# One level of Strassen's scheme for the first layer of two fused MLPs

## The chip, the cores and the metric

The kernel runs on one core of one Trainium2 chip. The core has TensorE (PE in the profile; its weight loads are PEld), VectorE (DVE), ScalarE (ACT), GpSimd (POOL) and SyncE (SP), each with an instruction queue of its own that it works through in order. They wait for each other by semaphores. Tiles are kept in SBUF, matmuls write to the eight PSUM banks, and data comes from and goes to DRAM by DMA, here issued by SP alone. The metric is the device time of one execution in microseconds (us); less is better.

## What is computed

Attention in two forms (full resolution within a narrow band, and on averages of four positions), and behind it two MLPs on 2304 tokens of width 512:

```python
def _attn_ref(q, k, v):            # 4 x 8 heads x 576 positions x 64, factor = 4
    q_d, k_d, v_d = (t.reshape(B, H, Sd, factor, D).mean(axis=3) for t in (q, k, v))
    out_up = np.repeat(sm_attn(q_d, k_d, v_d), factor, axis=2)
    scores = np.where(np.abs(pos[:, None] - pos[None, :]) < factor, scale * q @ k.T, -1e9)
    return out_up + softmax(scores) @ v

def _moe_ref(x, w_in, w_out):      # w_in 512 x 2048, w_out 2048 x 512
    h = x @ w_in
    return (h - np.tanh(h)) @ w_out

def _moe2_ref(x, w_gate, w_val, w_out):   # 512 x 1536, 512 x 1536, 1536 x 512
    gate = 1.0 / (1.0 + np.exp(-(x @ w_gate)))
    return gate * (x @ w_val) @ w_out
```

(The first function is shortened.) Matmuls take fp32 numbers as a high and a low part in the type fp32r, and add three products: high x high, low x high, high x low.

## The kernel before

The program is written engine by engine, with semaphores placed by hand; each engine's code is its order.

**Attention** runs over 16 units (two heads and 576 positions each). In each, PE makes scores and transposes, ACT exponentials, DVE maxima, denominators and the sum written to `x_all`, POOL scales rows (`normalise`) and sums v (`value_sums`). SP loads q, k and v two units ahead. In two of the units, each of ACT (`high_part`), POOL and DVE (`low_part`) also handles one or two weight slots of 512 columns.

**First phase** (`first_tile`, six tiles of 384 tokens): 16 chunks j of 128 of the 2048 columns. `hidden(s, j)` is 12 matmuls (L537: four slices of 128 of the depth, three products each) into one of four banks, ACT takes tanh (L752), DVE subtracts it (L988), copies the high part (L992) and makes the low part (L994), and `mix(s, j)` adds 12 matmuls (L556) into four banks that are kept over all 16 chunks and copied to `x_all` at the end of the tile (L770).

**Second phase** (`second_tile`, six tiles): 12 chunks; `gate_val(t, c)` is 24 matmuls (L600), ACT takes the sigmoid (L789), DVE makes the product and its parts (L1027, L1033, L1035), `project(t, c)` is nine matmuls of 512 columns (L618) into three kept banks. ACT copies these to `out_rows` and SP stores them.

Every weight is loaded from DRAM once, split once, and stays in its slot in SBUF (`w_slot`): the first ones in attention, most in the first tile, those of the second MLP at the end of the first phase.

## Time and profile before

| | |
|---|---|
| device time, median of three runs | 1015.34 us (1013.96 to 1016.18) |
| profiled execution: span, first to last instruction | 1013.6 us (its own device time isn't listed) |
| PE busy, matmuls | 985.9 us, 97%, 5936 matmuls |
| DVE, ACT, POOL busy | 443.5, 271.2, 138.2 us |
| moved by DMA | 42.3 MB |
| granted TensorE clock, mean | 0.995 of 2.4 GHz |

The span divides into attention up to some 160 us, the first phase up to 559 us and the second phase from there. A busy PE in the page isn't PE at its peak: what counts is how many matmuls there are and at what distance they follow. The page's digits show each engine's busy share in 40 slices of the span.

### The profile page before, as it was taken

How to read it: one execution, taken by the hardware profiler on the slowest of the kernel's cores; microseconds unless marked ns; L12 is line 12 of the kernel's file. 1: busy time of each engine (PE TensorE's matmuls, PEld its weight loads, DVE VectorE, ACT ScalarE, POOL GpSimd, SP SyncE). 2: the span in 40 equal slices, each digit the busy share in tenths (PEclk: the TensorE clock that was granted, in tenths of full speed). 3: DMA queues.
4: the chain of work that ended last, by engine and by line, in shares of the span. 5: the costliest groups of instructions: out<-in, count | busy, mean ns of one | idle time of the engine just before them, and what ended most of it. 6: DMA issues, size and time to landing. Idle time of an engine off the chain costs nothing.

```text
span 1013.6 us, 15938 instructions
## 1 busy us (share of the span) xinstructions
PE 985.9 (97%) x5936; PEld 939.1 (93%) x5936; DVE 443.5 (44%) x959; ACT 271.2 (27%) x826; POOL 138.2 (14%) x167
## 2 busy tenths in 40 slices
PE   8888889999999999999999999999999999999998
PEld 6777778999999999999999999999999999999997
DVE  7899998544343343333456422223223223223222
ACT  5777775331121121211244301101101001002001
POOL 4666666310000000000022100000000000000000
PEclk9899999999999999999999999999999999999999
DMA  5555439000000000000043200000000000000000
GB/s 155 147 144 143 125 99 320 1 1 1 1 1 0 0 0 0 0 0 0 2 131 131 79 1 1 32 1 1 31 0 6 25 0 19 13 0 31 0 0 31
DMA packets 30267, 42.31 MB, mean 42 GB/s; under 512 B 2592, under 2 KB 12832, under 8 KB 30240
## 3 DMA queue, kind: packets, MB, share of 16 engines
q1 hardware_dynamic: 30240, 41.95, 13.7%
q8 instruction: 16, 0.26, 0.1%
q14 instruction: 11, 0.09, 0.0%
HBM read 37.22 MB, written 4.72 MB: 41 GB/s over the span
## 4 chain that ended last, share of the span: by engine, by line
PE 85%; DVE 7%; issue 4%; ACT 2%; DMA 1%; POOL 0%; DVEq 0%; SPq 0%
PE bank L600 30%; PE bank L537 20%; PE bank L556 20%; PE bank L618 15%; ACT prob L654 2%; DVE row_max L841 1%; DVE row_den L857 1%; DVE neg_max L831 1%; DVE neg_max L848 1%; DVE row_max L824 1%; DVE qk_down L817 1%; DMA w_loaded<-in_moe_w_in_dram 1%; DVE x_all L892 0%; DVE row_max L839 0%; DVE row_inv L862 0%
## 5 line engine op out<-in xcount | busy, mean ns | idle before, releaser
L600 PE MATMUL bank<-x_parts,w_slot 128*128 128x384 f32 x1728 | 311.8, 335 | 0.0
L600 PEld LDWEIGHTS bank<-x_parts,w_slot 128*128 128x128 f32 x1728 | 303.0, 188 | 5.7
L537 PE MATMUL bank<-x_parts,w_slot 128*128 128x384 f32 x1152 | 215.2, 336 | 0.0
L556 PE MATMUL bank<-g_parts,w_slot 128*128 128x384 f32 x1152 | 213.2, 334 | 0.0
L537 PEld LDWEIGHTS bank<-x_parts,w_slot 128*128 128x128 f32 x1152 | 201.9, 189 | 0.2 <-issue 0.2
L556 PEld LDWEIGHTS bank<-g_parts,w_slot 128*128 128x128 f32 x1152 | 200.9, 188 | 0.0
L1027 DVE TENSOR_TENSOR g_full<-bank,g_full 128x384 f32<-128x384 f32 x72 | 40.2, 558 | 314.4 <-PE bank L600 314.1
L618 PE MATMUL bank<-w_slot,g_parts 128*128 128x512 f32 x648 | 160.5, 393 | 0.0
L618 PEld LDWEIGHTS bank<-w_slot,g_parts 128*128 128x128 f32 x648 | 120.6, 188 | 22.5
L789 ACT ACTIVATE g_full<-bank 128x384 f32<-128x384 f32 x72 | 35.4, 492 | 370.6 <-PE bank L600 370.6
L752 ACT ACTIVATE g_full<-bank 128x384 f32<-128x384 f32 x96 | 47.3, 492 | 274.4 <-PE bank L537 264.8
L988 DVE TENSOR_TENSOR g_full<-bank,g_full 128x384 f32<-128x384 f32 x96 | 53.5, 557 | 125.4 <-ACT g_full L752 125.1
L384 POOL TENSOR_TENSOR w_slot<-w_loaded,w_slot 128x512 fp32r<-128x512 f32 x28 | 37.2, 1330 | 380.5 <-ACT w_slot L680 380.4
L992 DVE CAST g_parts<-g_full 128x384 fp32r<-128x384 f32 x96 | 39.6, 413 | 87.7 <-PE bank L556 86.9
L994 DVE TENSOR_TENSOR g_parts<-g_full,g_parts 128x384 fp32r<-128x384 f32 x96 | 53.6, 559 | 3.3
L367 POOL TENSOR_TENSOR prob<-prob,row_inv 128x512 f32<-128x512 f32 (+1 forms) x64 | 47.3, 739 | 52.4 <-DVE row_inv L862 52.4
L654 ACT ACTIVATE prob<-bank,neg_max 128x128 f32<-128x128 f32 x128 | 45.0, 376 | 14.0 <-DVE neg_max L831 13.8
L680 ACT ACTIVATE w_slot<-w_loaded 128x512 fp32r<-128x512 f32 x68 | 40.5, 630 | 7.0 <-DMA w_loaded<-in_moe_w_out_dram 3.0
L1035 DVE TENSOR_TENSOR g_parts<-g_full,g_parts 128x384 fp32r<-128x384 f32 x72 | 40.2, 559 | 2.5
L430 PEld LDWEIGHTS bank<-qk_t 128*128 128x128 f32 x256 | 35.9, 203 | 1.5
L430 PE MATMUL bank<-qk_t 128*128 128x128 f32 x256 | 35.9, 286 | 0.0
L900 DVE TENSOR_TENSOR w_slot<-w_loaded,w_slot 128x512 fp32r<-128x512 f32 x40 | 32.4, 834 | 6.0 <-ACT w_slot L680 6.0
(71 smaller groups left out, 652.0 us busy)
## 6 DMA issues: line engine op xcount, KB each, us to landing
w_loaded<-in_moe_w_out_dram SPq DMA_DIRECT2D x28, 256.0 KB, 4.2
v_win<-in_v_dram SPq DMA_DIRECT2D x16, 320.0 KB, 4.2
qk_t<-in_k_dram SPq DMA_DIRECT2D x16, 288.0 KB, 4.4
qk_t<-in_q_dram SPq DMA_DIRECT2D x32, 144.0 KB, 4.6
v_four<-in_v_dram SPq DMA_DIRECT2D x16, 288.0 KB
out_dram<-out_rows SPq DMA_DIRECT2D x18, 256.0 KB, 2.1
w_loaded<-in_moe_w_in_dram SPq DMA_DIRECT2D x16, 256.0 KB, 4.6
w_loaded<-in_moe_w_gate_dram SPq DMA_DIRECT2D x12, 256.0 KB, 2.7
```

The source lines that it names most:

```text
L367: return pool.tensor_tensor(view, view, inv.unsqueeze(2).broadcast_to([view.shape[0], n, width]), ALU.mult)
L430: mm = pe.matmul(bk[:, i * P:(i + 1) * P], qk_t[:, par, hh, at], qk_t[:, par, 2, at], start=False, stop=(i == FULL - 1))
L537: mm = pe.matmul(bk[:, 0:T1], w[:, kk, :], x1_parts[:, part, kk, :], start=(kk == 0 and a == 0), stop=(kk == KC - 1 and a == 2))
L556: mm = pe.matmul(bank[B_ACC1 + m][:, 0:T1], w[:, m * P:(m + 1) * P], g1_parts[:, j % GB, part, :], start=(j == 0 and a == 0), stop=(j == N ...
L600: mm = pe.matmul(bank[base + c % 2][:, 0:T2], w[:, kk, :], x2_parts[:, part, kk, :], start=(kk == 0 and a == 0), stop=(kk == KC - 1 and a ...
L618: mm = pe.matmul(bank[B_ACC2 + tb][:, :], g2_parts[:, c % 2, part, tb * P:(tb + 1) * P], w, start=(c == 0 and a == 0), stop=(c == NC2 - 1 ...
L654: act.activation(prob[:, hh * NB + i, :], bank[B_S + hh][:, i * P:(i + 1) * P], ACT.Exp, bias=neg_max[:, c:c + 1], scale=SCALE, accum_out= ...
L680: act.activation(high, loaded, ACT.Copy).then_inc(s_whi, 1)
L752: act.activation(g1_full[:, j % 2, :], bank[B_H + j % HB][:, 0:T1], ACT.Tanh).then_inc(s_tanh, 1)
L988: dve.tensor_tensor(full, bank[B_H + j % HB][:, 0:T1], full, ALU.subtract).then_inc(s_g, 1)
L994: dve.tensor_tensor(parts[:, 1, :], full, parts[:, 0, :].bitcast(F32), ALU.subtract).then_inc(s_glo, 1)
L1027: dve.tensor_tensor(full, bank[B_VAL + c % 2][:, 0:T2], full, ALU.mult).then_inc(s_prod, 1)
```

## The change

The first layer of both MLPs is made by one level of Strassen's scheme (in Winograd's form). A quad is 768 tokens by 256 columns, and the depth of 512 is halved: two times two times two blocks. Instead of eight block products it takes seven, of sums and differences of blocks; each is six matmuls (`product`: two slices of the depth, three products). The last layer of each MLP is not changed in its number of matmuls.

- *Activations*: POOL makes three sums and one more (`x_sums`, `x_last_sum`), partly in place of the blocks in `x_all`; ACT and DVE make seven high and seven low parts of 768 elements (`x_high`, `x_low`) once per super tile of 768 tokens.
- *Weights*: for each quad, SP loads four raw blocks into one of two `stage` tiles, POOL makes three more sums and a difference (`weight_sums`), ACT the high part and POOL the low part of all seven (`weight_high`, `weight_low`, 1792 elements). Plain weights of the last layers go through `mid_raw` (`plain_high`, `plain_low`, 1024 elements). Since the seven parts of all weights do not fit in SBUF, each is stored to DRAM once prepared (`keep_first`, `keep_second`) and reloaded when used again (`load_win`, `load_mid`, `load_pair`, `load_wout`): 1.84 MB for a prepared first-layer weight, 1.05 MB for a plain one. Of in, three are prepared in attention, the rest in quads 1 to 5; gate, val and the second out in quads 6 to 23.
- *Sums of products* stay in PSUM banks A, B, C (one set for each of two quads in turn; for gate and val one set each): some products are accumulated onto a bank that ACT has copied (`copy_c`) and DVE adds the other (`add_c`).
- *Last layers*: no bank is kept over the chunks. Two banks take eight blocks of six matmuls per quad (`next_block`) or six of 512 columns (`row_block`), and DVE adds each to `x_all` (`add_block`, `add_rows`), also in the second phase, from where SP stores the result.
- All loops are written out.

The first phase is 24 quads in three rounds of eight (n = 0 to 23), the second 18 quads (m = 0 to 17) in three rounds of six. On PE the blocks of earlier quads stand between the products:

```python
            def first_quad(n):                      # PE
                first_product(n, 1)
                next_block(n - 2, 4)
                first_product(n, 7)
                next_block(n - 2, 5)
                first_product(n, 6)                 # waits for copy_c(n, C11)
                next_block(n - 2, 6)
                first_product(n, 2)
                next_block(n - 2, 7)
                first_product(n, 5)
                next_block(n - 1, 0)
                first_product(n, 4)
                next_block(n - 1, 1)
                first_product(n, 3)
                next_block(n - 1, 2)
                next_block(n - 1, 3)
```

The core of the diff:

```diff
+            def keep_first(n):
+                sl = win_slot(n)
+                sp.wait_ge(s_wlo, n + 1)
+                sp.dma_start(kept_in[n], flat_f32(win[sl][:, :, :, :, :])).then_inc(s_kept[sl], 16)
+                load_stage(n + 2)
+                sp.wait_ge(s_mlo, n + 1)
+                sp.dma_start(kept_mid[n], flat_f32(mid[n % 2][:, :, :, :])).then_inc(s_keptm[n % 2], 16)
+                load_plain(n + 1)
...
+            for n in range(N1):
+                if 2 <= n < Q1:
+                    keep_first(n)
+                if Q1 <= n + 1 < N1:
+                    load_win(n + 1)
+                if n >= Q1 - 2:
+                    keep_second(n - Q1 + 2)
+                if n >= Q1:
+                    load_mid(n)
...
+            def weight_sums(su):
+                st = stage[su % 2]
+                pool.wait_ge(s_raw[su % 2], 16 * (su // 2 + 1))
+                pool.tensor_tensor(st[:, 4, :], st[:, 2, :], st[:, 3, :], ALU.add).then_inc(s_wst, 1)
+                pool.tensor_tensor(st[:, 6, :], st[:, 0, :], st[:, 2, :], ALU.subtract).then_inc(s_wst, 1)
+                pool.wait_ge(s_wst, 4 * su + 1)
+                pool.tensor_tensor(st[:, 5, :], st[:, 4, :], st[:, 0, :], ALU.subtract).then_inc(s_wst, 1)
+                pool.wait_ge(s_wst, 4 * su + 3)
+                pool.tensor_tensor(st[:, 2, :], st[:, 1, :], st[:, 5, :], ALU.subtract).then_inc(s_wst, 1)
...
+            for u in range(UNITS):
+                for job in range(4):
+                    normalise(u, job)
+                if u in (2, 5, 8):
+                    weight_sums(u // 3)
+                if u in (3, 6, 9):
+                    weight_low(u // 3 - 1)
+                if u in (4, 10):
+                    plain_low(u // 6)
+                if u == 11:
+                    x_sums(0)
+                value_sums(u)
+            x_last_sum(0)
+            for n in range(N1):
+                if 1 <= n <= Q1 - 3:
+                    weight_sums(n + 2)
+                    weight_low(n + 2)
+                if n == 4:
+                    x_sums(1)
+                if 2 <= n < Q1:
+                    plain_low(n)
+                if n >= Q1 - 2:
+                    c, r = (n - Q1 + 2) // 3, (n - Q1 + 2) % 3
+                    if r < 2:
+                        weight_sums(Q1 + 2 * c + r)
+                        weight_low(Q1 + 2 * c + r)
+                    else:
+                        plain_low(Q1 + c)
...
+            def product(bk, weights, p, first, last):
+                for kk in range(KH):
+                    for a, (w, x) in enumerate(((0, 0), (1, 0), (0, 1))):
+                        mm = pe.matmul(bk[:, 0:T], weights[:, w, p - 1, kk, :], x_op[:, p - 1, x, kk, :], ...)
+                return mm
```

Where the order of instructions bears on the argument, it is shown here engine by engine.

On ACT, in the first phase before, a tile's row of tanh has the weights' high parts between (place: last tile, `g_full` is the tanh of a chunk, `w_slot` a weight slot):

```order
L752 ACTIVATE g_full<-bank 128x384 x5
L680 ACTIVATE w_slot<-w_loaded 128x512 x3
L752 ACTIVATE g_full<-bank 128x384
L680 ACTIVATE w_slot<-w_loaded 128x512 x3
L752 ACTIVATE g_full<-bank 128x384 x2
```

In the changed kernel, ACT's quad 3 (`g_parts` is the high part of the quad before, `c_sum` the three copies, `win` the high part of the weight of quad 5, `c_tanh` the tanh of the four blocks, `mid` the plain high part):

```order
L962 ACTIVATE g_parts_61<-c_sum_63 128x1536
L945 ACTIVATE c_sum_64<-bank 128x384 x3
L909 ACTIVATE win_54<-stage_59 128x1792
L956 ACTIVATE c_tanh<-c_sum_64 128x384 x2
L919 ACTIVATE mid_57<-mid_raw 128x1024
L956 ACTIVATE c_tanh<-c_sum_64 128x384
L956 ACTIVATE c_tanh<-bank 128x384
```

The high part of a weight, now of 1792 elements, stands ahead of the quad's first tanh.

On DVE, in the changed kernel, a quad from the low part of the one before on (L1225 is `add_c`, L1232 `g_tile`, L1254 `add_block`):

```order
L1238 TENSOR_TENSOR g_parts_61<-c_sum_63,g_parts_61 128x1536
L1254 TENSOR_TENSOR x_all<-bank,x_all 128x384 x3
L1225 TENSOR_TENSOR c_sum_64<-bank,c_sum_64 128x384
L1254 TENSOR_TENSOR x_all<-bank,x_all 128x384
L1225 TENSOR_TENSOR c_sum_64<-bank,c_sum_64 128x384
L1232 TENSOR_TENSOR c_sum_64<-c_sum_64,c_tanh 128x384
L1254 TENSOR_TENSOR x_all<-bank,x_all 128x384
L1232 TENSOR_TENSOR c_sum_64<-c_sum_64,c_tanh 128x384
L1225 TENSOR_TENSOR c_sum_64<-bank,c_sum_64 128x384
L1254 TENSOR_TENSOR x_all<-bank,x_all 128x384
```

The add of a block to `x_all`, which before had no counterpart (the banks were kept), stands behind the subtraction of tanh.

On POOL, before, attention's last unit is followed by nothing but low parts of weight slots:

```order
L360 TENSOR_TENSOR v_four<-v_four 72x2x256
L364 TENSOR_TENSOR v_down<-v_four 72x256
L384 TENSOR_TENSOR w_slot<-w_loaded,w_slot 128x512 x26
```

In the changed kernel, quads 3 and 4 on POOL (`stage` rows are the weight sums, `win` the low part, `mid` the plain low part, L532 to L536 `x_sums`):

```order
L505 TENSOR_TENSOR stage_59<-stage_59 128x256
L510 TENSOR_TENSOR win_54<-stage_59,win_54 128x1792
L516 TENSOR_TENSOR mid_57<-mid_raw,mid_57 128x1024
L500 TENSOR_TENSOR stage_58<-stage_58 128x256
L501 TENSOR_TENSOR stage_58<-stage_58 128x256
L503 TENSOR_TENSOR stage_58<-stage_58 128x256
L505 TENSOR_TENSOR stage_58<-stage_58 128x256
L510 TENSOR_TENSOR win_52<-stage_58,win_52 128x1792
L532 TENSOR_TENSOR x_tmp<-x_all 128x768
L534 TENSOR_TENSOR x_all<-x_all 128x2x384
L536 TENSOR_TENSOR x_tmp<-x_all 128x768
L516 TENSOR_TENSOR mid_56<-mid_raw,mid_56 128x1024
```

POOL's instructions are now up to 3.5 times as wide, and the plain low part stands last in each quad.

## Rows read from the trace of the kernel before

**Rows 1.** The page: busy us per engine; busy tenths in 40 slices

```profile
PE 985.9 (97%) x5936; PEld 939.1 (93%) x5936; DVE 443.5 (44%) x959; ACT 271.2 (27%) x826; POOL 138.2 (14%) x167
PE   8888889999999999999999999999999999999998
DMA  5555439000000000000043200000000000000000
```

**Rows 2.** The chain that ended last: start us, us, what

```profile
226.49 6.24 PE bank L537 x36
...
486.49 6.24 PE bank L556 x36
...
553.05 6.24 PE bank L556 x36
...
709.59 8.35 PE bank L600 x48
720.02 4.18 PE bank L600 x24
...
784.76 8.34 PE bank L600 x48
```

**Rows 3.** Groups by line and shape: count | busy us, mean ns | idle before

```profile
L994 DVE TENSOR_TENSOR g_parts<-g_full,g_parts 128x384 fp32r<-128x384 f32 x96 | 53.6, 559 | 3.3
L988 DVE TENSOR_TENSOR g_full<-bank,g_full 128x384 f32<-128x384 f32 x96 | 53.5, 557 | 125.4 <-ACT g_full L752 125.1
L752 ACT ACTIVATE g_full<-bank 128x384 f32<-128x384 f32 x96 | 47.3, 492 | 274.4 <-PE bank L537 264.8 <-DVE g_parts L994 9.5
L384 POOL TENSOR_TENSOR w_slot<-w_loaded,w_slot 128x512 fp32r<-128x512 f32 x28 | 37.2, 1330 | 380.5 <-ACT w_slot L680 380.4
L364 POOL TENSOR_TENSOR v_down<-v_four 72x256 f32<-72x256 f32 x16 | 11.6, 723 | 2.2
L979 DVE TENSOR_TENSOR x_parts<-x_all,x_parts 128x768 fp32r<-128x768 f32 x12 | 11.0, 955 | 0.4
L741 ACT ACTIVATE x_parts<-x_all 128x1536 fp32r x4 | 6.0, 1492 | 6.7 <-PE bank L600 6.7
```

**Rows 4.** The timeline of POOL and DVE in attention: start us, us, engine, line

```profile
35.97 0.66 POOL L367 TENSOR_TENSOR prob_d<-prob_d,row_inv 72x288 f32<-72x288 f32 x1
36.16 2.25 DVE L900 TENSOR_TENSOR w_slot<-w_loaded,w_slot 128x512 fp32r<-128x512 f32 x1
36.59 1.27 POOL L384 TENSOR_TENSOR w_slot<-w_loaded,w_slot 128x512 fp32r<-128x512 f32 x1
37.82 1.72 POOL L360 TENSOR_TENSOR v_four<-v_four 72x512 f32<-72x512 f32 x1
...
151.46 1.04 POOL L367 TENSOR_TENSOR prob<-prob,row_inv 128x512 f32<-128x512 f32 x1 [1.26 <-DVE row_inv L862]
151.84 0.68 DVE L848 TENSOR_TENSOR neg_max<-row_max,scales 128x3 f32<-128x3 f32 x1
...
169.81 0.68 DVE L900 TENSOR_TENSOR w_slot<-w_loaded,w_slot 128x512 fp32r<-128x512 f32 x1
```

**Rows 5.** Windows of one unit: us, then busy us per engine, clock, DMA, GB/s

```profile
core 0: us, PE busy (x) PEld busy (x) DVE busy (x) ACT busy (x) POOL busy (x), PEclk, DMA share, GB/s
18.90:29.60 10.70, 7.92 (x80) 6.92 (x78) 8.68 (x23) 6.72 (x30) 7.76 (x9) 1.00 0.72 214
29.60:40.60 11.00, 10.30 (x78) 9.55 (x78) 10.55 (x28) 8.29 (x38) 7.76 (x10) 0.69 0.55 159
58.90:68.00 9.10, 7.67 (x78) 6.90 (x78) 8.38 (x25) 6.74 (x34) 6.08 (x8) 1.00 0.55 133
```

**Rows 6.** A window with the DMA engines full; DMA issues with median us to landing

```profile
155.00:160.00 5.00, 5.00 (x27) 4.88 (x28) 2.17 (x6) 2.09 (x7) 4.58 (x6) 0.66 0.98 368
w_loaded<-in_moe_w_out_dram SPq DMA_DIRECT2D x28, 256.0 KB, 4.2
out_dram<-out_rows SPq DMA_DIRECT2D x18, 256.0 KB, 2.1
w_loaded<-in_moe_w_gate_dram SPq DMA_DIRECT2D x12, 256.0 KB, 2.7
```

**Rows 7.** PE's gap at 27 to 30 us, and windows with the clock

```profile
30.22 1.41 PE L480 MATMUL bank<-prob_t,v_win 128*64 128x120 f32 x12 [2.94 <-DVE prob_dt L878]
33.00:34.00 1.00, 1.00 (x7) 0.70 (x5) 0.99 (x2) 1.00 (x8) 0.78 (x1) 0.50 1.09 298
36.00:37.00 1.00, 1.00 (x8) 0.99 (x8) 1.00 (x2) 0.00 (x0) 1.00 (x3) 0.74 0.67 155
```

More of the change, by code:

```diff
@@ L29 @@
 MASKED = -1e30
+ORDER = (1, 7, 6, 2, 5, 4, 3)
+C11, C12, C21, C22 = range(4)
 def wait(eng, sem, value):
-    if not isinstance(value, int) or value > 0:
+    if value > 0:
         eng.wait_ge(sem, value)
@@ L255, in attention_and_mlps @@
[L255 to L260 removed]
+        s_raw = [sem(f"stage_loaded{i}") for i in range(2)]
+        s_rawm = sem("plain_loaded")
+        s_wst = sem("weight_sums")
+        s_whi = sem("weight_high")
+        s_wlo = sem("weight_low")
+        s_mhi = sem("plain_high")
+        s_mlo = sem("plain_low")
+        s_kept = [sem(f"kept_in_stored{i}") for i in range(3)]
@@ L410, in _ @@
+            for s in range(NS + 1, 2 * NS):
+                x_last_sum(s)
+                if s + 1 < 2 * NS:
+                    x_sums(s + 1)
         @block.tensor
@@ L633, in _ @@
+            for tb in range(TB):
+                row_block(N2 - 1, tb)
         @block.scalar
@@ new lines, in copy_c, with tanh @@
+            def copy_c(n, i):
+                a, _, c = (bank[b] for b in B_SUM[n % 2])
+                act.wait_ge(s_p1, 7 * n + position({C11: 1, C22: 7, C21: 6}[i]) + 1)
+                wait(act, s_glo, n - 1)
+                act.activation(c_sum[n % 2][:, i, :], (c if i == C22 else a)[:, 0:T], ACT.Copy).then_inc(s_c, 1)
+            def tanh(n, i):
+                a = bank[B_SUM[n % 2][0]]
+                if i == C12:
+                    act.wait_ge(s_p1, 7 * (n + 1))
+                    src = a[:, 0:T]
+                else:
+                    act.wait_ge(s_a, 3 * n + {C11: 1, C22: 2, C21: 3}[i])
+                    src = c_sum[n % 2][:, i, :]
+                wait(act, s_g, 4 * n)
+                act.activation(c_tanh[:, i, :], src, ACT.Tanh).then_inc(s_th, 1)
@@ new lines, in _, with copy_c2 @@
+            copy_probs(UNITS - 1)
+            copy_c(0, C11)
+            copy_mixed(UNITS - 1)
+            copy_c(0, C22)
+            copy_down(UNITS - 1)
+            x_high(0, 4)
+            x_high(0, 3)
+            first_quad(0, skip=2)
+            for n in range(1, N1):
+                first_quad(n)
+            g_high(N1 - 1)
+            def copy_c2(m, i, v_):
+                a, _, c = (bank[b] for b in B_SUM[v_])
+                act.wait_ge(s_p2, 14 * m + 2 * position({C11: 1, C22: 7, C21: 6}[i]) + v_ + 1)
+                if m < 2:
+                    act.wait_ge(s_glo, N1)
+                else:
+                    act.wait_ge(s_plo, m - 1)
+                dst = (cg_sum, cv_sum)[v_][m % 2][:, i if v_ == 0 else (C11, C21, C22).index(i), :]
+                act.activation(dst, (c if i == C22 else a)[:, 0:T], ACT.Copy).then_inc(s_c2, 1)
@@ L996, in first_tile @@
[L996 to L1008 removed]
+            averages(0, QUERIES)
```

1276 lines of the change are left out of this document (767 added, 509 removed).

## The prediction

> **What bounds the kernel now.** I read the page first: PE is busy 97% of the span, DVE 44%, the DMA engines almost idle after the first seventh [rows 1]. The chain says which PE work it is: from 226 us on it is nothing but matmuls. One first-phase tile follows the next after 553.05 - 486.49 = 66.56 us for 384 matmuls, 173.3 ns each; a second-phase tile takes 75.17 us (709.59 to 784.76), in which 24 gate and val matmuls take 4.18 us, 174.2 ns each [rows 2]. Reckoned back by six tiles from 559.3 us, the dense part starts at 159.9 us. It has no gap: each removed matmul is worth its whole pace, and each wait that the change puts before PE costs in full. Before it lies attention: 16 units of 9.1 us in which DVE is busy 8.4 us, ACT 6.7, POOL 6.1 [rows 5]. There the bound is a chain through DVE and ACT.
>
> **What is removed.** A quad is 768 tokens by 256 columns. Seven products of 6 matmuls replace eight: 24 quads of in save 144 x 173.3 ns = 25.0 us, 18 of gate and val save 216 x 174.2 ns = 37.6 us. Matmul shape and count elsewhere stay, so the pace should. **Sum: -62.6 us.** A full quad is 90 matmuls, 15.6 us (42 product and 48 next-layer ones).
>
> **What has one answer.** DVE's added work lies beside PE: per full quad 15 instructions like L988 at 0.56 us and one of 1536 elements at 1.76 (L994 scaled by columns), 10.2 of 15.6 us; ACT has 7 x 0.49 + 1.49 = 4.9 us [rows 3]. A second-phase quad (23.0 us of PE) needs 11.4 us of DVE and 4.72 MB of reloaded weights, 12.8 us at 368 GB/s [rows 6]: hidden, and so is the bank hand-over, since every bank is read two PE steps (2.1 us and more) before it is needed. What is not hidden is the preparation of weights: POOL sums (4 of 256 elements), ACT high part (1792), POOL low part (1792), store, reload.
>
> **Prices of its steps.** POOL takes 0.72 us for 256 elements [rows 3] and 1.27 us for 512 [rows 4]: 2.15 ns an element, so 2.9 us for four sums, 4.0 us for 1792 elements (4.65 if 1.33 us for 512 is scaled plainly), 2.4 for the 1024 of plain weights, 1.8 for the 768 of one activation sum. ACT: 1792/1536 x 1.49 = 1.7 us. Transfers: 368 GB/s while the engines were full, plus 2 us (a gate load of 256 KB lands in 2.7 us, of which 0.7 is transfer; a store in 2.1) [rows 6]. A prepared in weight (1.84 MB) takes 5.0 us, plain weights 2.85, raw ones (0.52 MB) 1.4.
>
> **The port.** A DVE instruction that reads SBUF only does not run beside one of POOL: L900, 0.68 us alone, took 2.25 us and ended 0.55 us after POOL's L384, though DVE stood there first while POOL's previous one ran; L848 with 3 elements took 0.68 us and ended with POOL's [rows 4]. POOL's longest is 1.7 us now; it becomes 4.0. The Trainium skill ("SBUF — State Buffer", Who interferes with whom) has it that the shared port is held for the whole instruction, and that a DVE instruction with at most one SBUF input, outside the two-port modes, is free of it. By that rule the block adds (PSUM and SBUF) never wait, only those queued behind a subtraction of two SBUF tiles do; if every DVE instruction waited, each heavy quad below would cost about 2 us more.
>
> **Attention, +17 us (6 to 28).** The nearest price: two units with one weight of 512 on each of POOL, ACT and DVE took 10.8 us instead of 9.1 [rows 5], +1.7 for 3.4 us of work. These go: -3.4. Added in POOL's queue behind a unit's scaling, ahead of value_sums: low parts of 4.0 us in units 3, 6, 9, which hold DVE's row work (3.3 each, 10); sums in 2, 5, 8 (1 each, 3); plain low parts in 4 and 10 (1.7 each, 3.4); three activation sums, 5.5 us, in 11 (3.5). Together 43 us of work on POOL and ACT; half of it, as in the two units, would be 21. Two bursts of 3.9 MB (10.7 us) stand ahead of q, k and v loads on the one queue: +3 for both, 0 to 8. Two ACT copies of x leave the end, -2. Lower end: all fits POOL's idle 3 us a unit.
>
> **Start of the first phase, +10 us (6 to 15).** Quad 0 has no blocks of an earlier one to put between its products: the product that waits for the last activation parts (POOL 1.8, ACT 0.9, DVE 0.9 after values of unit 15) starts some 4 us late. Quad 1 waits for copy_c behind g_high of quad 0 (2.4) and for the port (2); quad 2 for the port (1.6).
>
> **Round 1, quads 3 to 5, +30 us (15 to 45): the largest term.** SP loads raw weights of quad n+2 only in keep_first(n), after it has waited for plain_low(n-1) and queued behind it the plain store, the plain load and the store of win n: 3.9 MB, 10.7 + 2 = 12.7 us. Then sums 2.9, high 1.7, low 4.0, plain_low 2.4: a cycle of 23.7 us against 15.6. It bites PE, as ACT stands at weight_high(n+2) ahead of tanh(n, C11), DVE at g_tile(n, C11), behind it add_block(n-1, 0), without which PE's block 2 has no bank. Quad 3: plain_low(2) ends some 15 us into quad 2, which takes 17.2; 15 + 12.7 + 2.9 + 1.7 + 4.0 - 17.2 = 19.1 us (21.5 if POOL's plain_low goes ahead of DVE, as its queued ones do in [rows 4]) is when g_tile may start, and 1.1 us later block 2, due at 13.5: 8 us. Quads 4 and 5: 2 x (23.7 - 15.6) = 16, and x_sums(1) stands in POOL's queue of quad 4 ahead of plain_low: 5.5.
>
> **Quads 6 and 7, +18 us (8 to 25).** In quad 6 POOL does plain_low(6), then sums and low part of the first gate weight; ACT stands at its high part until 19 us into the quad, tanh(C21) behind it, and g_tile(C21) then meets the 4.0 us low part: 8 us. Behind quad 7 the first reloaded win is issued after plain_low(7), with the plain store and plain load ahead of it: 3.4 MB, 9.3 + 2 us, of which 10 fall on PE.
>
> **Rounds 2 and 3, +28 us (12 to 50).** Ten of these sixteen quads store a 1.84 MB weight. High part at 1.4 us after product 5, low part done at 7.1, then store, raw load and load_mid(n): 3.4 MB, 9.3 + 2: mid lands 18.4 us after product 5, its block is due at 15.6. Since a late block delays the product behind it, half of this remains (1.4), and g_tile(C21) at the port adds 1 to 1.7: 2.3 x 9 = 21, with 5 for quad 15 and 2 for quad 23, where DVE has seven activation parts more (6.7 us).
>
> **Phase change and end, +6 us (2 to 12).** The last plain store, load_mid(23) and pair 0 (3.67 MB, 10 + 2 us) stand in a row behind quad 23, covered by 14 blocks (14.6 us): 3. The last six row blocks wait for sigmoid, product, high and low part (4.3 us, covered 2.8): 1.5; 1.5 for activation changes.
>
> **The sum.** 17 + 10 + 30 + 18 + 28 + 6 = 109; 109 - 62.6 = +46; the profiled span 1013.6 becomes 1060. The profiled execution's own time is not listed; the median of the three runs is 1.7 us above its span, so **1062 us**.
>
> **Rivals.** (a) *The queue's transfers run side by side*, so a small load does not wait for the store ahead. For it: no row shows a transfer of 1.8 MB or loads beside stores. Against it: 256 KB land after 4.2 us (median) where many are queued and after 2.7 where three are [rows 6]. Quads 3 to 5 cost 8 instead of 30, rounds 2 and 3 22, the phase change 4: 1032. The Trainium skill ("DMA: Bandwidth & Descriptors", Queues, rings and completion order) says that each engine consumes its descriptors in ring order; the landings agree, and by that rule (a) falls. (b) *The preparation is hidden, and the kernel is faster.* Three quads are prepared in attention; if that lead, DVE's slack of 5 us a quad and the bank pairs absorb the waits, from quad 3 on only 12 us remain (the port, 0.5 us each): 17 + 10 + 6 + 12 - 62.6, 996 us. It decides below (62.6 - 33)/21 = 1.4 us of stall a quad. Against it: 23.7 against 15.6 us. (c) *Stores and loads mixed give 300 GB/s*, and POOL's steps take their upper prices: transfers 3 us longer per cycle in some fourteen quads, less what overlaps, attention at 24: 1092. (d) *The clock.* After 2.94 us without matmuls PE's clock fell from 2.4 to 1.2 GHz for some 7 us [rows 7]. I put this at nothing, since in quads 3 to 7 PE is not the bound. The Trainium skill ("TensorE: Matmul & The Clock Gate", Why this matters for your kernels) warns that idle stretches between bursts lower the clock; if some six long stalls each cost half of such 7 us, 20 us more: 1080.
>
> **How the numbers follow.** Forecast 0.50, (a) 0.12, (b) 0.12, (c) 0.18, (d) 0.08. The range leaves out (b) and the far part of (c): 1015 to 1105. A measurement of this kernel tells 0.2% (2 us) from no change: faster 0.12, same 0.03, slower 0.85.
>
> **What would show it.** Right: PE waits at block 2 of quads 3 to 5 for x_all of DVE, ACT waits at weight_high for POOL, raw weights land some 12 us after plain_low; 173 and 174 ns a matmul; a second phase of about 413 us with hardly a wait; attention ending near 172 us. Wrong: raw weights landing in 4 us, unit length unchanged with a low part in it, or PE above 97% in the first phase.

## The result, and the profile after

The changed kernel takes 1081.82 us (median of four, 1080.85 to 1082.69) where the kernel before took 1015.76 beside it: a ratio of 1.0657, with a 95% interval of 1.0642 to 1.0672. It is 66 us slower. The forecast was 46 us slower, 1062 us, with a range of 1015 to 1105. The direction and the mechanism held. The sum was 20 us short.

The page of the changed kernel, to be held against [rows 1]; busy us, share of the span and instructions, then the span in 40 slices:

```profile
span 1080.2 us, 14974 instructions
PE 962.9 (89%) x5576; PEld 903.4 (84%) x5576; DVE 695.8 (64%) x1123; ACT 421.7 (39%) x996; POOL 338.4 (31%) x277
PE   8777858897867698998899989999999999999997
DVE  8997978665666576677667683544674445645445
POOL 5786766424533652434443331000030000000000
PEclk9998888897878899999999998999999999999999
DMA  5556565033346767786578758455446555464531
```

PE has the 360 matmuls less that the scheme saves, but in slices 7 to 24, the first phase, it is full only in places (digits of 6 to 9): in [rows 1] a row of nines starts at slice 7. From slice 25 on, the second phase, it is full again.

The first product of quad 0 starts at 183.0 us. These windows of the changed kernel are attention's last units, quads 0 to 2, 3 to 5, 6 and 7, 8 to 22, and 23 with the blocks behind it:

```profile
150.00:183.00 33.00, 23.74 (x227) 21.13 (x225) 24.05 (x66) 22.67 (x102) 16.50 (x20) 0.90 0.66 207
183.00:232.70 49.70, 43.10 (x239) 40.91 (x238) 33.51 (x50) 19.82 (x34) 22.91 (x18) 0.90 0.12 48
232.70:310.60 77.90, 56.86 (x272) 54.38 (x271) 46.12 (x49) 22.77 (x31) 34.22 (x21) 0.80 0.42 155
310.60:363.30 52.70, 34.98 (x181) 34.34 (x180) 30.10 (x37) 17.58 (x25) 20.97 (x13) 0.86 0.67 250
363.30:624.10 260.80, 242.95 (x1351) 237.22 (x1352) 182.36 (x247) 100.78 (x144) 111.44 (x63) 0.98 0.72 280
624.10:661.70 37.60, 32.99 (x163) 31.51 (x162) 26.55 (x39) 12.39 (x17) 12.77 (x6) 0.86 0.66 258
```

(The columns are those of [rows 5].) A full quad's 90 matmuls take 15.6 us, so quads 3 to 5 lose 31.1 of 77.9 us, and quads 6 and 7 lose 21.5. What PE waited for from 150 us on, in total, number of times, longest one:

```profile
PE bank L729 <- DVE x_all L1254: 44.8, 20, 10.2
PE bank L661 <- DMA win<-kept_in: 10.4, 1, 10.4
PE bank L594 <- DMA qk_t<-in_q_dram: 6.5, 1, 6.5
PE bank L729 <- DMA mid<-kept_mid: 5.6, 5, 2.1
```

In quads 3 to 5 the engine named first, DVE, is the last link and not the start. Follow quad 4 through five engines of the changed kernel (start us, us, engine, line, tiles, count, idle before and its releaser):

```profile
251.77 2.68 POOL L516 TENSOR_TENSOR mid<-mid_raw,mid 128x1024 fp32r<-128x1024 f32 x1
254.48 0.33 SPq L361 DMA_DIRECT2D kept_mid<-mid  x1
256.33 1.03 SPq L345 DMA_DIRECT2D stage<-in_moe_w_in_dram  x1
266.49 0.74 POOL L500 TENSOR_TENSOR stage<-stage 128x256 f32<-128x256 f32 x1 [12.03 <-DMA stage<-in_moe_w_in_dram]
269.46 1.70 ACT L909 ACTIVATE win<-stage 128x1792 fp32r<-128x1792 f32 x1 [3.72 <-POOL stage L505]
271.24 4.01 POOL L510 TENSOR_TENSOR win<-stage,win 128x1792 fp32r<-128x1792 f32 x1 [1.81 <-ACT win L909]
271.61 4.06 DVE L1232 TENSOR_TENSOR c_sum<-c_sum,c_tanh 128x384 f32<-128x384 f32 x1 [1.63 <-ACT c_tanh L956]
275.59 0.54 DVE L1254 TENSOR_TENSOR x_all<-bank,x_all 128x384 f32<-128x384 f32 x1
276.19 2.29 PE L729 MATMUL bank<-g_parts,mid 128*128 128x384 f32 x6 [2.65 <-DVE x_all L1254]
```

POOL's plain low part ends at 254.45 (251.77 + 2.68), and only then does SP store it and load the next raw weight, which is there 12.0 us later. Behind it stand sums, the high part, the low part, the g tile beside it (4.06 us instead of 0.56), the add that frees a bank, and PE. This is the cycle that the forecast described, with 12.7 us for the transfers.

| stretch | forecast | measured |
|---|---|---|
| matmuls removed | -62.6 | -62.6 |
| attention | +17 (6 to 28) | +27.6 |
| quads 0 to 2 | +10 | +10.9 |
| quads 3 to 5 | +30 | +31.1 |
| quads 6 and 7 | +18 | +21.5 |
| quads 8 to 22, and 23 | +28 | +26.8, and 23 with the next row |
| quad 23 with phase change, end | +6 | +9.6 and +1.7 |
| sum | +46 | +66.6 |

Measured is the time between first products, less 15.6 us a quad (28.1 for quad 23 with the blocks behind it; 7.3, 11.4 and 15.6 for quads 0 to 2, less the 4.5 us that the kernel before loses there). The second phase takes 22.92 us a quad (forecast 23.0) without a gap.

### The profile page after: what moved, and what is told of

It is laid out like the page before. It is cut to its first block, busy times and chain, and to the rows that moved or that the text cites. A ratio compares the mean times of both kernels' runs of the same rounds, so it can differ in the third digit from the quotient of the medians.

```text
span 1080.2 us, 14974 instructions
## 1 busy us (share of the span) xinstructions
PE 962.9 (89%) x5576; PEld 903.4 (84%) x5576; DVE 695.8 (64%) x1123; ACT 421.7 (39%) x996; POOL 338.4 (31%) x277
## 4 chain that ended last, share of the span: by engine, by line
PE 59%; DVE 11%; DMA 10%; POOL 10%; issue 6%; ACT 3%; SPq 2%; POOLq 0%; DVEq 0%; ACTq 0%
PE bank L661 32%; PE bank L833 14%; PE bank L729 9%; DMA mid<-kept_mid 4%; DMA stage<-in_moe_w_in_dram 3%; POOL prep L510 2%; DMA qk_t<-in_q_dram 2%; DVE qk_down L1103 2%; DVE neg_max L1115 2%; DVE c_sum L1232 1%; PE bank L598 1%; POOL mid L516 1%; DVE row_den L1138 1%; DMA win<-kept_in 1%; ACT prob L873 1%
## 5 line engine op out<-in xcount | busy, mean ns | idle before, releaser
L729 PE MATMUL bank<-g_parts,mid 128*128 128x384 f32 x1152 | 244.1, 352 | 52.9 <-DVE x_all L1254 44.8
L661 PE MATMUL bank<-x_op,pair 128*128 128x384 f32 x1512 | 276.5, 335 | 0.0
L661 PEld LDWEIGHTS bank<-x_op,pair 128*128 128x128 f32 x1512 | 265.3, 188 | 7.4
L729 PEld LDWEIGHTS bank<-g_parts,mid 128*128 128x128 f32 x1152 | 212.8, 199 | 63.8 <-DVE x_all L1254 53.1
L661 PE MATMUL bank<-x_op,win 128*128 128x384 f32 x1008 | 210.9, 347 | 15.0 <-DMA win<-kept_in 10.4
L661 PEld LDWEIGHTS bank<-x_op,win 128*128 128x128 f32 x1008 | 186.2, 197 | 16.0 <-DMA win<-kept_in 10.7
L833 PE MATMUL bank<-wout,p_parts 128*128 128x512 f32 x648 | 163.6, 393 | 2.5 <-issue 2.5
L833 PEld LDWEIGHTS bank<-wout,p_parts 128*128 128x128 f32 x648 | 120.3, 188 | 23.4 <-issue 2.9
L1254 DVE TENSOR_TENSOR x_all<-bank,x_all 128x384 f32<-128x384 f32 x168 | 91.7, 552 | 72.4 <-PE bank L729 72.1
L1232 DVE TENSOR_TENSOR c_sum<-c_sum,c_tanh 128x384 f32<-128x384 f32 x72 | 104.4, 1450 | 33.1 <-ACT c_tanh L956 31.7
L544 POOL TENSOR_TENSOR x_all<-x_all,x_tmp 128x768 f32<-128x768 f32 x6 | 11.9, 1984 | 254.5 <-DVE x_op L1167 254.5
L945 ACT ACTIVATE c_sum<-bank 128x384 f32<-128x384 f32 x72 | 34.8, 487 | 71.1 <-PE bank L661 71.1
L1225 DVE TENSOR_TENSOR c_sum<-bank,c_sum 128x384 f32<-128x384 f32 x72 | 40.0, 556 | 21.8 <-PE bank L661 21.6
L1238 DVE TENSOR_TENSOR g_parts<-c_sum,g_parts 128x1536 fp32r<-128x1536 f32 x24 | 44.0, 1835 | 10.3 <-ACT g_parts L962 10.3
L962 ACT ACTIVATE g_parts<-c_sum 128x1536 fp32r<-128x1536 f32 x24 | 35.7, 1486 | 37.6 <-DVE c_sum L1232 37.6
## 6 DMA issues: line engine op xcount, KB each, us to landing
pair<-kept_pair SPq DMA_DIRECT2D x36, 1792.0 KB, 10.6
```

Source lines behind the costliest of these rows:

```text
L661: mm = pe.matmul(bk[:, 0:T], weights[:, w, p - 1, kk, :], x_op[:, p - 1, x, kk, :], start=(first and kk == 0 and a == 0), stop=(last and k ...
L729: mm = pe.matmul(bk[:, 0:T], w[:, wp, f, m * P:(m + 1) * P], g[:, gp, 2 * f + t, :], start=(f == 0 and a == 0), stop=(f == 1 and a == 2))
L833: mm = pe.matmul(bk[:, :], g[:, gp, 2 * f + t, cols], w[:, wp, f, :], start=(f == 0 and a == 0), stop=(f == 1 and a == 2))
L1225: dve.tensor_tensor(dst, src[:, 0:T], dst, ALU.add).then_inc(s_a, 1)
L1232: dve.tensor_tensor(dst, src, c_tanh[:, i, :], ALU.subtract).then_inc(s_g, 1)
L1238: dve.tensor_tensor(g_parts[n % 2][:, 1, :, :], c_sum[n % 2][:, :, :], g_parts[n % 2][:, 0, :, :].bitcast(F32), ALU.subtract).then_inc(s_g ...
```

## Experiments

All ratios are to the kernel before, timed beside them. A table of all of them, with the same stretches in us, stands at the end of the section.

**Raw weights one quad earlier.** Only SP's order changes.

```diff
-                load_stage(n + 2)
+                for su in {0: (2,), 1: (3, 4), 7: ()}.get(n, (n + 3,)):
+                    load_stage(su)
```

> Only the order in SP's program changes: the raw weights are loaded one quad earlier (quad n+3 instead of n+2 in keep_first). Theory A (the load of raw weights stands behind plain_low and three transfers, a cycle of 24 us): quads 3 to 5, which take 25.2, 22.9 and 29.9 us in the changed kernel, fall to about 55 us together, and the whole to about 1060 us from 1081.8. Rival B (POOL's own work and the port set the cycle, the load is hidden): less than 5 us gained.

Measured: 1058.25 us, 1.0428 (1.0403 to 1.0452). Quads 3 to 5 take 52.7 us instead of 77.9, and POOL no longer waits for a raw in weight. Attention became 4 us longer with two raw weights in its second burst. Theory A: the transfer, not POOL, ACT or the port, carried four fifths of the largest term (25.2 of 31.1 us).

**Stores of attention behind its last load.** The stores of weights 0 and 1 leave rounds 2 and 5 of attention; the loads stay.

```diff
-                if r == 2:
-                    keep_first(0)
-                if r == 5:
-                    keep_first(1)
+                if r in (2, 5):
+                    load_stage(r // 3 + 2)
+                    load_plain(r // 3 + 1)
             load_v(ROUNDS - 1, 1)
+            for n in range(2):
+                sp.dma_start(kept_in[n], flat_f32(win[n][:, :, :, :, :])).then_inc(s_kept[n], 16)
+                sp.wait_ge(s_mlo, n + 1)
+                sp.dma_start(kept_mid[n], flat_f32(mid[n][:, :, :, :])).then_inc(s_keptm[n], 16)
```

> The stores of the first two prepared weights go from units 5 and 11 of attention to behind its last load. Theory A (q and k loads queue behind 3.9 MB twice, two units take 16 instead of 10 us): the first product of the first phase begins 9 to 11 us earlier than 183.0 us, the whole about 1071 us. Rival B (POOL's low parts lengthen these two units, the loads are only late because of them): less than 3 us.

Measured: 1069.49 us, 1.0538 (1.052 to 1.0556), and the first product 12 us earlier. Theory A, with 1 us more than its 9 to 11. In the changed kernel SP's queue and the chain of attention show how the second burst got at PE:

```profile
145.31 0.52 SPq L358 DMA_DIRECT2D kept_in<-win  x1
145.87 0.43 SPq L345 DMA_DIRECT2D stage<-in_moe_w_in_dram  x1
146.73 1.90 SPq L361 DMA_DIRECT2D kept_mid<-mid  x1
148.69 1.22 SPq L352 DMA_DIRECT2D mid_raw<-in_moe_w_out_dram  x1
149.95 1.30 SPq L321 DMA_DIRECT2D qk_t<-in_k_dram  x1
151.30 3.17 SPq L324 DMA_DIRECT2D qk_t<-in_q_dram  x2
...
153.15 9.14 DMA qk_t<-in_q_dram
162.33 0.61 PE bank L594
```

Not only do the loads of q land behind the burst (9.14 us): SP itself needs 3.17 us to issue two of them where it needed 1.11 with a shorter queue, and it starts on them some 5 us later than in a unit without a burst.

**Reload of mid ahead of the stores.**

```diff
+                if n >= Q1:
+                    load_mid(n)
                 if n >= Q1 - 2:
                     keep_second(n - Q1 + 2)
-                if n >= Q1:
-                    load_mid(n)
```

> In rounds 2 and 3 the load of the plain weights is issued before the store of the prepared ones, not behind it. Theory A (block 0 of a quad waits for mid behind a 1.84 MB store): PE's waits for mid, 7.6 us in all, go to nothing, and the whole falls by 6 to 9 us to about 1074 us. Rival B (the port between DVE and POOL sets these quads; a late mid only hides it): the waits for mid go, those for DVE's x_all grow, less than 3 us gained.

Measured: 1075.55 us, 1.0598 (1.058 to 1.0616); quads 8 to 22 fall from 260.8 to 255.3 us, quad 23 by 2.8. Theory A.

**The low part in seven pieces.** `weight_low` issues seven POOL instructions of 256 columns instead of one of 1792.

> POOL's low part of 1792 elements is made in seven instructions of 256. Theory A (a DVE instruction with two SBUF inputs waits for the end of POOL's instruction only): DVE's subtraction of tanh, 1.45 us on average in the changed kernel against 0.56 alone, falls to 0.9 or less and the whole by 15 to 25 us, in attention too. Rival B (POOL's queued instructions keep the port): the average stays near 1.45 us and the whole is the same or 5 us longer, since seven short ones take 1 us more than one.

Measured: 1096.29 us, 1.0808 (1.0785 to 1.083), 14.5 us slower than the changed kernel. The time is a miss for both theories. The g tiles (count, busy us, mean ns) show that DVE did get in between, as Theory A had it; first the changed kernel, then this one:

```profile
L1232 DVE TENSOR_TENSOR c_sum<-c_sum,c_tanh 128x384 f32<-128x384 f32 x72 | 104.4, 1450 | 33.1 <-ACT c_tanh L956 31.7
L510 POOL TENSOR_TENSOR prep<-stage,prep 128x1792 fp32r<-128x1792 f32 x12 | 48.6, 4047 | 89.3 <-ACT prep L909 89.3
```

```profile
L1235 DVE TENSOR_TENSOR c_sum<-c_sum,c_tanh 128x384 f32<-128x384 f32 x72 | 51.7, 719 | 53.6 <-ACT c_tanh L959 52.9
L513 POOL TENSOR_TENSOR prep<-stage,prep 128x256 fp32r<-128x256 f32 x84 | 71.3, 885 | 83.7 <-ACT prep L912 83.7
```

But a low part now takes 71.3/12 = 5.9 us instead of 4.05, and quads 8 to 22 take 279.7 us, 18.9 more. PE's waits there say what it was: for DVE's adds they fall from 11.9 us in all to 5.1, and for the reload of mid they grow from 5.6 us (five times) to 23.6. In quad 13, which starts at 449.9, this kernel shows (waits in total, times, longest; then a timeline and a piece of the chain):

```profile
PE bank L732 <- DMA mid<-kept_mid: 23.6, 5, 6.6
446.64 6.76 POOL L513 TENSOR_TENSOR prep<-stage,prep 128x256 fp32r<-128x256 f32 x7 [9.04 <-ACT prep L912]
454.27 0.95 SPq L394 DMA_DIRECT2D mid<-kept_mid  x1
454.27 9.71 DMA mid<-kept_mid
```

SP stores a weight when its low part is done and loads mid behind it. The low part ends 3.5 us into the quad instead of 0.8, and PE waits 4.61 us for mid instead of 0.61. So Theory A was right on DVE, and its gain was more than taken back by the order of transfers. Pieces with mid ahead of the stores weren't tried.

**The three moves together.**

> The three moves of SP's order together: raw weights loaded one quad earlier, the stores of weights 0 and 1 behind attention's last load, and the reload of mid ahead of the stores in each quad. Alone they gave -23.6, -12.3 and -6.3 us against the changed kernel's 1081.8. Theory A (three separate waits, each with its own place: start and quads 3 to 5, attention, quads 8 to 23): they add up, 1081.8 - 42.2 = 1040 us (1036 to 1046). Theory B (they shorten one and the same chain, the queue of transfers, so that the second and third bring less once the first is in): 1050 to 1058 us.

Measured: 1039.68 us, 1.0242 (1.0225 to 1.0259). They add up within the scatter of the runs, Theory A: against the changed kernel 11.4 us in attention, 25.1 in quads 3 to 5 and 5.4 in quads 8 to 22.

**The low part cut to 64 columns**, on top of the three moves (from weight 3 on, but for weight 8). This kernel leaves out most of each low part, so its output isn't the reference's; it gives a price only.

> The kernel with the three moves, and GpSimd's low part of each weight from number 3 on (but for number 8) done on 64 of its 1792 columns, so about 0.3 to 0.4 us in place of 4.05; the low parts that are left out are stale, and the output is not the reference's. Transfers, ScalarE's passes and the sums stay. Theory A (what is left of quads 3 to 22 is the 4 us low part, on GpSimd's chain and against VectorE's g tiles): quads 8 to 22 take 236 to 242 us (from about 255), L1232's mean falls from 1.45 to about 0.8 us, and the kernel comes some 20 us below e5_three, at 1015 to 1025 us. Theory B (it is ScalarE's passes and the transfers): quads 8 to 22 stay at 250 us or more, and the kernel is within 8 us of e5_three.

Measured: 1011.05 us, 0.9964 (0.9951 to 0.9976). Quads 8 to 22 fall from 255.4 to 236.9 us, 18.5 us for ten low parts, and the mean of the 72 g tiles from 1.40 us to:

```profile
L1238 DVE TENSOR_TENSOR c_sum<-c_sum,c_tanh 128x384 f32<-128x384 f32 x72 | 57.7, 802 | 16.0 <-ACT c_tanh L962 15.5
```

Theory A, and 4 us below its range for the kernel: what the order of transfers left over is the low part, 1.85 us for each on average. The shares are uneven. Seven of the ten bring 1.3 us each (a quad of 16.9 us becomes one of 15.6), and 8.8 us lie in quads 16 and 17, behind the quad with the activation parts. So a 4.05 us instruction on an engine that is 31% busy cost PE a third of its length in an ordinary quad. This edit takes away POOL's time and the meeting with the g tile together; the next one keeps POOL's time.

**The same work at another time.** The sums of a weight one quad ahead of its other parts; the high part behind ACT's first copy; so the low part falls where DVE adds out of PSUM. In short:

```diff
 ACT      copy_c(n, C11)
+         weight_high(n + 2)
          copy_c(n, C22)
          copy_c(n, C21)
-         weight_high(n + 2)
 POOL     (quads 1 to 5; the same for gate and val from quad 6 on)
-         weight_sums(n + 2)
          weight_low(n + 2)
+         weight_sums(n + 3)
          plain_low(n)
```

> The same work, in another order on three engines: the four sums of a weight one quad earlier than its high and low part; ScalarE's high part right behind its first copy of a quad (copy_c of C11) instead of behind the third; GpSimd's low part therefore at about 4 to 9 us of a quad, where VectorE adds out of PSUM, instead of beside the four g tiles; SP's order as in the kernel with three moves, with every weight stored as soon as its low part is made. Theory A (what costs in quads 8 to 22 is the meeting of the low part with the g tiles): L1232's mean falls below 1.0 us, quads 8 to 22 take 236 to 244 us, quads 6 and 7 together some 8 us less, the kernel at 1010 to 1025 us. Theory B (VectorE is held up wherever the low part stands, or ScalarE's 1.7 us early in the quad delays the copies that TensorE waits for): quads 8 to 22 at 252 to 262 us, the kernel at 1035 to 1050 us.

Measured: 998.7 us, 0.9846 (0.983 to 0.9863). Theory A, and below its range: 41 us less than the same work with only SP's order changed, and 1.5% faster than the kernel before. DVE and POOL in one of its quads:

```profile
365.74 4.07 POOL L518 TENSOR_TENSOR prep<-stage,prep 128x1792 fp32r<-128x1792 f32 x1 [9.88 <-ACT prep L919]
366.21 0.56 DVE L1264 TENSOR_TENSOR x_all<-bank,x_all 128x384 f32<-128x384 f32 x1 [1.38 <-PE bank L739]
368.29 0.56 DVE L1264 TENSOR_TENSOR x_all<-bank,x_all 128x384 f32<-128x384 f32 x1 [1.52 <-PE bank L739]
369.33 0.56 DVE L1235 TENSOR_TENSOR c_sum<-bank,c_sum 128x384 f32<-128x384 f32 x1 [0.48 <-PE bank L671]
```

Beside the same 4 us instruction that held the g tile for 4.06 us, adds with one operand in PSUM take 0.56 us, as alone. The g tiles of this kernel (count, busy us, mean ns):

```profile
L1242 DVE TENSOR_TENSOR c_sum<-c_sum,c_tanh 128x384 f32<-128x384 f32 x72 | 57.1, 795 | 1.6 <-ACT c_tanh L966 0.6
```

The mean was 1.40 us with the three moves, at the same 4.06 us for a low part, and PE's waits for DVE's adds in quads 8 to 22 fall from 18.1 us to 5.6. So at an unchanged length it is the place of the low part that costs; ACT's high part and the sums moved with it. The Trainium skill ("SBUF — State Buffer", Who interferes with whom) says that a DVE instruction with two SBUF inputs contends with a GpSimd instruction that reads SBUF, and that one with at most one SBUF input, outside the two-port modes, does not. These rows agree.

Twelve of the 18 us in quads 8 to 22 came back this way, and some 20 us in quads 6 and 7. Of PE's waits there, 10.34 us for the first reload of win, which no longer stands behind the plain store of quad 7, and 7.35 us for an add of DVE's, only one of 1.4 us is left. Quads 3 to 5 gain 5.4 us and quads 0 to 2 4.9; how much of it each of the moved parts brought wasn't tested apart.

**Three low parts of attention done twice**, in the changed kernel.

> The changed kernel with the low part of weights 0, 1 and 2, which GpSimd makes during attention, done twice each (4.05 us more, three times); everything else as it is, and the output the same. It gives the price of such a low part during attention, which the forecast had put at 3.3 us each. Theory A (GpSimd is in attention's chain through its scalings of the probabilities, so its time counts nearly in full): the first product comes 9 to 12 us later than at 183.0 us, the kernel at 1091 to 1094 us. Theory B (the low parts hide beside the other engines, and attention's 27.6 us are transfers alone): under 3 us later, 1082 to 1085 us.

Measured: 1088.06 us, 1.0729 (1.0711 to 1.0747); the first product at 190.5 instead of 183.0 us. It lies between the theories, and the units say why (length us, by DVE's first row maximum; 9.0 with nothing added):

| unit | 4 | 7 | 10 |
|---|---|---|---|
| changed kernel | 12.1 | 16.3 | 12.2 |
| low part twice | 15.7 | 16.1 | 15.7 |

In units 4 and 10 the second low part costs 3.5 us, as Theory A had it; in unit 7 it costs nothing, where the burst holds the unit anyway.

**Activation parts of the last quads later**, on top of the retimed kernel. DVE's parts 1, 7, 6 and 2 stand behind one more add each, its 5, 4 and 3 (and ACT's 4 and 3) in the next quad.

> e7_retimed with the activation parts of a round's last quad (7, 15, 23) moved: VectorE's parts 1, 7, 6 and 2 each stand behind one more bank-freeing add, and its parts 5, 4 and 3, with ScalarE's 4 and 3 and GpSimd's next activation sums, follow in the next quad; ScalarE's pass over the weight stands behind its first two activation parts. In e7_retimed the quads 7, 8, 14 to 16 and 23 take 2.1, 2.5, 0, 5.0, 1.8 and 8.4 us more than their matmuls (15.6 us, and 28.1 for quad 23 with the blocks behind it). Theory A (in these quads VectorE stands at an activation part in front of an add without which TensorE has no bank): quad 15 below 18 us, quad 23 at 29 to 32 us, 9 to 14 us less in all, the kernel at 985 to 990 us. Theory B (VectorE has simply too much to do there, so the time moves to the next quad): under 4 us less, 995 to 999 us.

Measured: 993.78 us, 0.9797 (0.9781 to 0.9814). 4.9 us less, between the theories. Quad 23 behaves as in A (36.5 to 31.4 us), since 12 blocks follow it in which DVE has time. Quads 15 and 16 (38.0 to 36.4) and 7 and 8 (35.8 to 36.8) behave as in B: moved work is late in the next quad instead.

**POOL's work in attention spread**, on top of the retimed kernel: low parts in halves in two units, one activation sum a unit, weight 2's low part and the plain weights 1 in quads 0 and 1. In short (the number is the unit):

```diff
-                if u in (3, 6, 9):
-                    weight_low(u // 3 - 1)
-                if u == 11:
-                    x_sums(0)
+                3: weight_low(0, half 0), 4: weight_low(0, half 1), 5: plain_low(0), ...
+                8: weight_low(1, half 0), 9: weight_low(1, half 1), 10: two sums of weight 2,
+                11, 12, 13: one x_sum each, 14: two sums of weight 2
```

> e7_retimed with GpSimd's weight work of attention spread: the low parts of weights 0 and 1 in two halves of 896 columns in two units, the sums of weights 1 and 2 two by two, the three activation sums in three units instead of one; the low part of weight 2 and the plain weights 1 are made in quads 0 and 1 instead. In e7_retimed a unit with a low part of 4.0 us takes 12.1 to 12.5 us, one with the activation sums 13.4, one with four sums 10.6, one with nothing 9.0, and the first product starts at 171.4 us. Theory A (GpSimd has 1.3 us free in each unit, and what goes beyond it counts in full): units of 9.0 to 10.6 us, the first product at 157 to 162 us, quads 0 to 2 up to 4 us longer, the kernel at 988 to 994 us. Theory B (each more instruction of GpSimd costs by itself, as in e4_low_split where 256 columns took 0.81 to 0.89 us, or VectorE is held up once per instruction whatever its length): the first product after 166 us, the kernel at 995 us or more.

Measured: 992.23 us, 0.978 (0.9764 to 0.9797). The first product starts at 161.0 us instead of 171.4, Theory A; units take 9.2 to 10.6 us, and a half low part takes half the time:

```profile
93.85 2.08 POOL L520 TENSOR_TENSOR win<-stage,win 128x896 fp32r<-128x896 f32 x1
```

Half of it was given back in quad 1, which takes 18.5 us instead of 13.3.

**Both of these**, and then **with ACT's copies of quad 1 ahead of the high part of quad 0's g**:

> The edits of e9_parts_late and e10_spread together in e7_retimed. They touch different stretches (quads 7, 8, 15, 16, 23 and attention with quads 0 and 1), so by both Theories A the gains add up: 998.7 - 11 - 8 = about 980 us (974 to 985). If each holds as its Theory B: 992 to 999 us.

Measured: 989.14 us, 0.9743 (0.9726 to 0.9759). A miss for both theories, between their ranges: of the 11.4 us of the two, 9.6 were found. Quads 0 and 1 took 36.8 us against 34.3 in the profiled executions; twelve matmuls in quad 0 took 3.86 us in this one and 2.35 in the next kernel's, so part of that is the clock.

> e11_both with one change of order on ScalarE: in quad 1 its copies of C11 and C22 stand ahead of the high part of quad 0's g instead of behind it. In e11_both that high part waits until 183.35 us for VectorE's last g tile of quad 0, which stands behind the low part of weight 2, and the copy behind it holds TensorE's third product of quad 1 for 5.15 us; quad 1 takes 19.5 us where its matmuls need 11.4. Theory A (the place of the copies is what costs here): quad 1 takes 15.5 to 17 us, the kernel 985 to 987 us. Theory B (the first block of quad 0 waits for the same high part two products later anyway, so TensorE stands there instead): under 1.2 us less, 988 to 989.5 us.

Measured: 985.9 us (983.93 to 989.75), 0.9738 (0.9707 to 0.9769). The trace is Theory A's, quad 1 at 16.6 instead of 19.5 us, but the interval covers that of the kernel above: by the measured time this gain isn't told from nothing. The page of this kernel:

```profile
span 982.0 us, 14984 instructions
PE 928.5 (95%) x5576; PEld 872.9 (89%) x5576; DVE 659.2 (67%) x1123; ACT 421.8 (43%) x996; POOL 327.1 (33%) x279
PE   8878877899989999999999999999999999999997
PEclk9999999999999999999999999999999999999999
```

The matmuls are those of the changed kernel, but PE is busy 928.5 us with them instead of 962.9: the difference of 34.4 us is matmuls at a low clock and matmuls that wait halfway (the mean granted clock is 0.997 here and 0.949 there).

| kernel | us | first product | q 0-2 | q 3-5 | q 6-7 | q 8-22 | q 23 |
|---|---|---|---|---|---|---|---|
| changed | 1081.8 | 183.0 | 49.7 | 77.9 | 52.7 | 260.8 | 37.6 |
| raw weights early | 1058.3 | 187.2 | 47.5 | 52.8 | 53.1 | 260.7 | 36.2 |
| stores late | 1069.5 | 171.1 | 49.8 | 77.9 | 52.5 | 260.6 | 36.2 |
| mid first | 1075.6 | 183.2 | 49.7 | 78.1 | 52.5 | 255.3 | 34.8 |
| low part in seven | 1096.3 | 184.4 | 45.0 | 82.0 | 49.3 | 279.7 | 35.7 |
| three moves | 1039.7 | 171.6 | 49.7 | 52.8 | 53.1 | 255.4 | 37.1 |
| low part of 64 columns | 1011.1 | 171.3 | 46.3 | 48.1 | 52.2 | 236.9 | 34.8 |
| retimed | 998.7 | 171.4 | 44.8 | 47.4 | 33.3 | 243.3 | 36.5 |
| low part twice | 1088.1 | 190.5 | 47.5 | 78.1 | 52.3 | 260.6 | 37.6 |
| parts late | 993.8 | 171.8 | 44.8 | 47.4 | 34.8 | 241.3 | 31.4 |
| spread | 992.2 | 161.0 | 49.9 | 47.4 | 33.3 | 242.4 | 35.3 |
| both | 989.1 | 160.6 | 52.4 | 47.4 | 35.7 | 240.5 | 31.4 |
| copies first | 985.9 | 160.3 | 46.9 | 47.4 | 34.8 | 241.3 | 31.4 |
| matmuls alone | | | 34.3 | 46.8 | 31.2 | 234 | 28.1 |

## Why the prediction was right or wrong

**The removed matmuls: right.** Quads without a stall take 15.6 us, second-phase quads 22.92, as the pace of [rows 2] gives. The second phase is hidden, as said.

**Attention: the term that was mis-sized.** Forecast +17, measured +27.6. Its parts are told apart by the retimed kernel, in which stores no longer disturb the units, and by the two experiments on attention. Three units with a low part are 3.1 to 3.5 us longer than 9.04 (forecast 3.3 each: right); units with four sums 1.5 each (forecast 1), the two with a plain low part 1.0 (forecast 1.7), the activation sums 5.2 over two units (forecast 3.5): 21.8 in all instead of 19.9. The two units that the kernel before lengthened, [rows 5], count -4.4 instead of -3.4. What was mis-sized is one term: "Two bursts of 3.9 MB (10.7 us) stand ahead of q, k and v loads on the one queue: +3 for both, 0 to 8." They cost 11.9 at the first product (12.3 in the kernel's time), outside its bound (21.8 - 4.4 + 11.9 - 2 for the ACT copies = 27.3 of the 27.6). I had taken most of a burst as covered by the unit's lead in loads. The rows of SP above show what no row of before did: the burst delays the issue as well as the landing. The spread of 6 to 28 held only because of the other terms' bounds.

**Quads 0 to 2: right in sum** (10 against 10.9). The shares were less so: quad 0 loses 6.7 us where some 4 were forecast, quad 1 3.0 where it was 4.4. The copy behind g_high, 0.98 us of PE's wait in quad 1 here, becomes 4.05 us in the kernel with spread work and 5.15 in the one with both edits.

**Quads 3 to 5: right in size and in mechanism** (30 against 31.1). 12.0 and 12.95 us from the plain low part to the sums, forecast 12.7. Moving the raw load alone takes 25 us of it away; the low part has 4.7 of the rest (52.8 to 48.1 us when it is cut).

**Quads 6 and 7: right in mechanism, a little short** (18 against 21.5). The wait for the first reloaded win is one line:

```profile
363.33 2.29 PE L661 MATMUL bank<-x_op,win 128*128 128x384 f32 x6 [10.40 <-DMA win<-kept_in]
```

10.4 us, forecast 10. The other, for the add behind the g tile, is 7.36 us in quad 7, forecast 8. The line of the reload shows what was left out: the six matmuls behind the wait take 2.29 us instead of 1.2.

**Quads 8 to 22: the right sum from wrongly shared terms.** Forecast for quads 8 to 23 was 28, of which 2.3 for each weight: 1.4 for the late mid and about 1 for the port. Measured, the late mid is 5.4/10 = 0.54 for each. The port was right in an ordinary quad: 1.3 us, forecast 1 to 1.7. What made up for the late mid is the quads behind the activation parts of quad 15: forecast 5, measured 10.3 (19.6 and 21.9 us for quads 16 and 17), of which 8.8 go with the low part. That the whole came out within 2 us was luck.

**Phase change: short, and here the clock is part of it** (6 against 11.3 with the end). Of the 9.6 us of quad 23, PE is idle for 4.6, mostly for adds behind DVE's activation parts, and busy for 32.99 instead of 28.1:

```profile
645.35 2.29 PE L729 MATMUL bank<-g_parts,mid 128*128 128x384 f32 x6 [1.75 <-DVE x_all L1254]
648.35 13.54 PE L729 MATMUL bank<-g_parts,mid 128*128 128x384 f32 x60 [0.71 <-DVE x_all L1254]
```

Sixty matmuls take 13.54 us (11.17 in the kernel with both edits), and six take 2.29 instead of 1.2. In the last kernel the same stretch runs at a granted clock of 1.00, and takes 31.4 us.

**Rivals.** (a), transfers side by side, is out: raw weights landed after 12 us, not after 4. (b), preparation hidden, is out for this order, but not for the work: with the same matmuls, transfers and weight parts, another order reaches 986 to 999 us; in the retimed kernel the stall from quad 3 to 23 is (0.6 + 2.1 + 9.3 + 8.4)/21 = 0.97 us a quad, below the 1.4 from which (b) decides. My reason against it, "23.7 against 15.6 us", was the length of one cycle in the order given, not the load of an engine. (c) gave 1092: transfers were not slower than I had them in the cycles, so it is out, though attention's part of it came true. (d) gave 1080, close to the result, but attention alone brought half of the missing 20 us; what the clock cost is in the last section. The figures 996 of (b) and 1080 of (d) are spans; with the 1.7 us that the forecast adds they are 998 and 1082, and that (d) then equals the measured time is luck.

## What to carry to other kernels

A prepared operand that is made beside the matmuls has a cycle (load, sums, high part, low part, store) and a place in the queue of each engine; read off the cycle's length from plain lows to the next sums, and if it is longer than the stretch of work that hides it, take the queue's order apart before the work. Work of GpSimd that reads SBUF belongs where VectorE has instructions with an operand in PSUM, and beside a two-SBUF-operand instruction with a bank-freeing add behind it a 4.05 us low part cost TensorE 1.3 us in an ordinary quad, and more in the two quads behind the activation parts (8.8 us together). Cutting it up is no remedy while a store and a load wait for its end. Bulk stores belong behind, not between, the small loads that a chain waits for.
